# Thirteen held weight pieces, paired weight loads, one transposition and the expert tail reordered

## The edit

Five edits.

- **First turn of g at its own step's end.** `g_transposes(n, 0)` moves from step n+1 (between `hidden(n+1, 0)` and `hidden(n+1, 1)`) to the end of step n, behind `scores`. On ScalarE `gT_copy(n-1, 0)` moves ahead of `hidden_reads(n, 0)` in most steps.
- **Thirteen pieces held.** `early` grows from 9 to 13 quarters, which are loaded in steps 2 to 8. Room comes from a smaller DMA scratch (`dynamic_dma_scratch_size=1024`) and from `part` and `dT`, which become one buffer laid over `phi` in `cst`; `part_copy(n)` now also waits for `dk_psum` n, the transposition of the tile before.
- **Pairs.** The host lays w1 and w2 out by pairs of experts, so that one load brings two quarters with rows of 8 KB (1 MB); two pairs of places are not adjacent and take two loads of 512 KB (quarters 12 and 13, and 42 and 43). The ring has 44 places, 11 stages. The last stage comes in 4 loads of 512 KB with rows of 4 KB, first halves first.
- **Tail of TensorE.** Stage 8 goes ahead of the second `expert_turns`; `slot_rows(0)` goes into the middle of stage 13; `combine(0)` is cut in three, after stage 13, after stage 14 and after the first half of stage 15.
- **Banks.** `combine(1)` turns over seven PSUM banks and not five.

```diff
-        early = sb("early", [P, 9216])
+        early = sb("early", [P, 13312])
...
-        part = sb("part", [P, P])
-        dT = sb("dT", [P, P])
...
+        part = dT = cst[:, 2 * P:2 * P + KD * NS]
...
+        pairs = [in_early + QB * i for i in range(0, EARLY - 1, 2)]
+        pairs += [(in_early + QB * (EARLY - 1), in_att), in_att + QB]
+        for f in range(0, FC):
+            pairs += [in_hi + QB * 2 * f, in_lo + QB * 2 * f]
+        pairs += [in_att + QB * ATT, in_g, in_tmp, in_wout, in_wout + 2 * QB, (in_tmp + 2 * QB, in_wout + 7 * QB)]
+        RING = 2 * len(pairs)
+        STAGES = RING // 4
...
+            sp.wait_ge(sc_psum, N)
+            sp.dma_start(place(3, 1), w1[0, 3][:, QUARTER:2 * QUARTER]).then_inc(stage_ready[3], 16)
+            sp.wait_ge(o_psum, N)
+            sp.wait_ge(xT_psum, N)
+            load_pair(3, 1)
+            for f in range(FC):
+                sp.wait_ge(h_psum, (N - 1) * FC + f + 1)
+                load_pair(4 + f, 0)
+                load_pair(4 + f, 1)
+            load_pair(8, 0)
+            sp.wait_ge(slot_psum, N - 2)
+            load_pair(8, 1)
+            sp.wait_ge(g_done, N * FC)
+            load_pair(9, 0)
+            sp.wait_ge(si_psum, 1)
+            load_pair(9, 1)
+            sp.wait_ge(si_psum, 2)
+            load_pair(10, 0)
+            sp.wait_ge(si_psum, 4)
+            load_pair(10, 1)
+            for stage in range(STAGES, 15):
+                sp.wait_ge(stage_used, stage - STAGES + 1)
+                load_pair(stage, 0)
+                load_pair(stage, 1)
+            sp.wait_ge(stage_used, 15 - STAGES + 1)
             for part_of in range(2):
-                for c in range(4):
-                    if part_of == 0:
-                        sp.wait_ge(stage_used, (60 + c - RING) // 4 + 1)
-                    load_quarter(15, c, part_of)
+                for x in range(2):
+                    load_pair(15, x, part_of)
...
                 if n == 2:
                     pe.wait_ge(wp_sb, 1)
                     logits(*prev2)
-                if prev:
-                    g_transposes(*prev, 0)
...
                 if nxt2:
                     scores(*nxt2)
+                if here:
+                    g_transposes(*here, 0)
...
             expert_hidden(1, 2)
             expert_hidden(1, 3)
+            expert_out(8)
             expert_turns(1)
-            for stage in range(8, 13):
+            for stage in range(9, 13):
                 expert_out(stage)
+            expert_out(13, (0, 1))
             slot_rows(0)
-            expert_out(13)
-            combine(0)
+            expert_out(13, (2, 3))
+            combine(0, 0)
             expert_out(14)
-            expert_out(15)
+            combine(0, 1)
+            expert_out(15, (0, 1))
+            combine(0, 2)
+            expert_out(15, (2, 3))
             slot_rows(1)
-            combine(1)
+            for a in range(PAIRS // 4):
+                combine(1, a)
...
                 need(act, lT_psum, n)
+                need(act, dk_psum, n)
                 A(part[:, :], l_bank(n)[:, 0:P], ACT.Copy).then_inc(part_sb, 1)
```

More of the change, by code:

```diff
@@ L22, in build @@
     FT = F // P
-    E, _, _, FE = w1.shape
+    E, FE = 2 * w1.shape[0], w1.shape[3] // 2
     NS = 4 * E
@@ L103, in build, with place, landings @@
             "w_hi", "w_lo", "qT", "hs", "early", "g", "wout"))
-        EARLY, ATT, WF, LATE, LEFT_G, TMP = 9, 3, 16, 2, 2, 3
+        EARLY, ATT, WF, LATE, LEFT_G, TMP = 13, 3, 16, 2, 2, 3
         assert offset["x_hi"] >= in_att + ATT * QB and offset["hs"] >= in_att + (ATT + LATE) * QB
         assert offset["early"] >= in_tmp + TMP * QB and offset["wout"] >= in_early + EARLY * QB
[L107 to L119, removed]
+        pairs = [in_early + QB * i for i in range(0, EARLY - 1, 2)]
[5 more added lines that the diff above has]
+        STAGES = RING // 4
+        assert RING % 4 == 0
+        ring, ring_halves = [], []
+        for i, o in enumerate(pairs):
+            if isinstance(o, int):
+                t = nc.alloc_sbuf_tensor_at(f"place{i}", [P, 2 * QUARTER], f32, offset=o)
+                ring.append(t)
+                ring_halves.append([t[:, 0:QUARTER], t[:, QUARTER:2 * QUARTER]])
+            else:
+                ring.append(None)
+                ring_halves.append([nc.alloc_sbuf_tensor_at(f"place{i}_{x}", [P, QUARTER], f32, offset=o[x])[:, :]
+                                    for x in range(2)])
+        def place(stage, half):
+            return ring_halves[2 * (stage % STAGES) + half // 2][half % 2]
+        def landings(stage):
+            return sum(1 if ring[2 * (stage % STAGES) + x] else 2 for x in range(2))
         HC = DM // 2
@@ L142, in build @@
         sl = ps("sl", [P, 512])
-        o_bank = [at[:, 0, :], at[:, 1, :], gb[:, :], at[:, 2, :], sl[:, :]]
+        o_bank = [at[:, 0, :], at[:, 1, :], gb[:, :], at[:, 2, :], sl[:, :], hb[:, 0, :], hb[:, 1, :]]
+        o_banks = (5, 7)
         h_banks = [hb[:, 0:2, :], at[:, 0:2, :]]
@@ L247, in _, with load_pair @@
         def _(sp):
-            def load_quarter(stage, c, part=None):
-                dst = place(stage, c)[:, :]
+            def load_pair(stage, x, part=None):
                 i = stage - 8
[L252 to L256, removed]
+                src = w1[2 * (stage // 4) + x, stage % 4] if i < 0 else w2[i // 4, 2 * (i // 2 % 2) + x, i % 2]
+                at_once = ring[2 * (stage % STAGES) + x]
+                if part is None and at_once:
+                    sp.dma_start(at_once[:, :], src).then_inc(stage_ready[stage], 16)
+                    return
+                for half in (range(2) if part is None else (part,)):
+                    sp.dma_start(place(stage, 2 * x + half), src[:, QUARTER * half:QUARTER * half + QUARTER]
+                                 ).then_inc(last_ready if part else stage_ready[stage], 16)
             def load_qk(n):
@@ L285, in _ @@
                 load_v(n)
-                if n < 7:
-                    for i in range(2 * (n - 2), min(2 * n - 2, EARLY)):
-                        load_quarter(i // 4, i % 4)
+                if n < 2 + EARLY // 2:
+                    load_pair((n - 2) // 2, n % 2)
+                elif n == 2 + EARLY // 2:
+                    sp.dma_start(place(3, 0), w1[0, 3][:, 0:QUARTER]).then_inc(stage_ready[3], 16)
                 if n == 4:
@@ L593, in expert_hidden @@
                 stage = 4 * grp + kd
-                pe.wait_ge(stage_ready[stage], 64)
+                pe.wait_ge(stage_ready[stage], 16 * landings(stage))
                 for half in range(2):
@@ L620, in combine_turns, with expert_out @@
                 i.then_inc(cT_psum, 1)
-            def expert_out(stage):
+            def expert_out(stage, js=range(4)):
                 ch, grp, fth = (stage - 8) // 4, (stage - 8) // 2 % 2, stage % 2
                 cs = slice(HC * ch, HC * ch + HC)
-                pe.wait_ge(stage_ready[stage], 64)
-                for j in range(4):
+                if js[0] == 0:
+                    pe.wait_ge(stage_ready[stage], 32 if stage == 15 else 16 * landings(stage))
+                for j in js:
                     ft = 4 * fth + j
@@ L630, in expert_out @@
                     if stage == 15 and j == 2:
-                        pe.wait_ge(last_ready, 64)
+                        pe.wait_ge(last_ready, 32)
                     for c in range(4):
                         i = mm(y_bank[ch][grp][NS * c:NS * c + NS, 0:HC], hT[grp][:, ft, NS * c:NS * c + NS],
-                               place(stage, c)[:, HC * j:HC * j + HC], start=ft == 0, stop=ft == FET - 1)
-                i.then_inc(stage_used, 1)
+                               place(stage, c // 2 * 2 + j // 2)[:, HC * (2 * (c % 2) + j % 2):][:, 0:HC], start=ft == 0, stop=ft == FET - 1)
+                if js[-1] == 3:
+                    i.then_inc(stage_used, 1)
             def slot_rows(ch):
@@ L641, in slot_rows, with combine @@
                 mm(mb[:, cs], srep[:, :], so[:, cs], start=True, stop=True).then_inc(rep_psum, 1)
-            def combine(ch):
+            def combine(ch, a):
                 cs = slice(HC * ch, HC * ch + HC)
-                pe.wait_ge(s_kept, ch + 1)
-                if ch == 0:
+                if a == 0:
+                    pe.wait_ge(s_kept, ch + 1)
+                if ch == 0 and a == 0:
                     pe.wait_ge(hT_act, 2)
@@ L649, in combine @@
                     pe.wait_ge(cT_dve, 1)
[L650 to L664, removed]
+                nb = o_banks[ch]
+                for m in range(2):
+                    for r in range(4):
+                        j = 4 * a + r
+                        q = PAIRS * ch + (j - nb if j >= nb else -1)
+                        if m == 0 and q >= 0:
+                            pe.wait_ge((o_dve, o_act)[q % 2], q // 2 + 1)
+                        if m == 0 and q >= 1:
+                            pe.wait_ge((o_act, o_dve)[q % 2], (q + 1) // 2)
```

(21 more changed lines are left out.)

## What the kernel has to compute

```
attn  = chunked attention with 8 memory slots, 4 batches x 8 heads x 768 x 64   -> x [3072, 512]
h     = x @ w_in                      (512 -> 2048, w_in given)
g     = (a0 + a1 h + a2 h^2 + a3 h^3) / (1 + |b0||h| + |b1| h^2 + 1e-6)
y     = g @ w_out                     (2048 -> 512)
logits = y @ phi                      (512 -> 32 slots: 8 experts x 4)
d     = softmax(logits over the 3072 tokens);  slot_in = d.T @ y
per expert e: slot_out = relu(slot_in[e] @ w1[e]) @ w2[e]      (w1: 512 x 1024, w2: 1024 x 512)
out   = softmax(logits over the 32 slots) @ slot_out           [3072, 512]
```

## Baseline

| | us |
|---|---|
| median of 3 runs | 524.55 (524.44 to 525.28) |
| the profiled execution, its own time | 524.7 |
| its span in the trace | 522.9 |
| PE busy in the span | 505.4 (97%) |
| DVE busy | 439.8 (84%) |
| ACT busy | 399.3 (76%) |
| moved by DMA | 85.29 MB, mean 163 GB/s |

### Its profile

One profiled execution on the slowest core, in us unless ns is written; L12 is line 12 of the kernel. 1 busy time (PEld: TensorE's weight loads), 2 busy tenths in 40 slices (PEclk: granted clock), 3 DMA queues, 4 the chain that ended last, 5 costly groups with the idle time before them and its releaser, 6 DMA issues.

```text
span 522.9 us, 15793 instructions
## 1 busy us (share of the span) xinstructions
PE 505.4 (97%) x6568; PEld 380.8 (73%) x6568; DVE 439.8 (84%) x821; ACT 399.3 (76%) x776; POOL 0.2 (0%) x4
## 2 busy tenths in 40 slices
PE   7899999999999999999999999999999999999984
PEld 7667777877787787778777777877787787643442
DVE  5898999999999999999999999999999999751132
ACT  1878989888988988898888889888988988821122
POOL 0000000000000000000000000000000000000000
PEclk9999999999999999999999999999999999999998
DMA  8982275345113221312221231322113125999998
GB/s 338 419 347 102 84 263 199 119 172 182 43 62 104 60 85 62 104 43 72 92 81 65 61 105 44 96 68 79 68 61 103 47 79 207 414 408 410 409 404 363
DMA packets 23398, 85.29 MB, mean 163 GB/s; under 512 B 2592, under 2 KB 2720, under 8 KB 21408
## 3 DMA queue, kind: packets, MB, share of 16 engines
q1 hardware_dynamic: 23184, 84.09, 43.9%
q10 hardware_dynamic: 144, 0.20, 0.1%
HBM read 77.99 MB, written 6.29 MB: 161 GB/s over the span
## 4 chain that ended last, share of the span: by engine, by line
PE 90%; DMA 4%; ACT 2%; DVE 1%; SPq 1%; issue 1%; DVEq 0%; ACTq 0%
PE hb L407 18%; PE hb L409 17%; PE hb L408 17%; PE gb L337 9%; PE sl L454 4%; PE at L337 4%; PE mb L431 4%; PE at L384 3%; PE at L360 3%; DMA place<-w 2%; DMA g<-w_in 2%; PE at L597 1%; PE hb L597 1%; PE mb L439 1%; PE hb L343 1%; SPq L256 1%
## 5 line engine op out<-in xcount | busy, mean ns | idle before, releaser
L407 PE MATMUL hb<-w_hi,x_hi 128*128 128x512 f32 x384 | 162.8, 424 | 1.6 <-DVE x_lo L924 1.6
L409 PE MATMUL hb<-w_hi,x_lo 128*128 128x512 f32 x384 | 152.0, 396 | 0.0
L408 PE MATMUL hb<-w_lo,x_hi 128*128 128x512 f32 x384 | 151.5, 394 | 0.0
L716 ACT ACTIVATE hs<-hb 128x512 f32<-128x512 f32 x96 | 57.1, 595 | 48.3 <-PE hb L409 47.0
L409 PEld LDWEIGHTS hb<-w_hi,x_lo 128*128 128x128 f32 x384 | 72.3, 188 | 17.7
L407 PEld LDWEIGHTS hb<-w_hi,x_hi 128*128 128x128 f32 x384 | 72.3, 188 | 15.9 <-issue 2.0
L408 PEld LDWEIGHTS hb<-w_lo,x_hi 128*128 128x128 f32 x384 | 72.6, 189 | 11.8
L933 DVE SCALAR_TENSOR_TENSOR h<-h,few,ab 128x512 f32<-128x512 f32 x96 | 71.8, 748 | 10.6 <-ACT h L720 10.4
L938 DVE SCALAR_TENSOR_TENSOR tt<-tt,cst,hs 128x512 f32<-128x512 f32 x96 | 72.2, 752 | 3.4
L725 ACT ACTIVATE h<-h,few 128x512 f32<-128x512 f32 x96 | 70.2, 731 | 5.8 <-DVE h L933 4.4
L948 DVE SCALAR_TENSOR_TENSOR g<-tt,cst,h 128x512 f32<-128x512 f32 x96 | 71.5, 746 | 2.3 <-ACT h L729 0.2
(11 more groups left out here) (150 smaller groups left out, 539.8 us busy)
## 6 DMA issues: line engine op xcount, KB each, us to landing
place<-w SPq DMA_DIRECT2D x60, 512.0 KB, 9.3
v_in<-v_windows SPq DMA_DIRECT2D x24, 520.0 KB, 3.6
kw<-k_windows SPq DMA_DIRECT2D x24, 512.0 KB, 4.4
qT<-q_t SPq DMA_DIRECT2D x24, 256.0 KB, 2.8
wout<-w_out_t SPq DMA_DIRECT2D x4, 1024.0 KB, 15.2
wout<-w_out SPq DMA_DIRECT2D x4, 1024.0 KB, 7.8
g<-w_in SPq DMA_DIRECT2D x3, 1024.0 KB, 10.7
out_dram<-o_c SPq DMA_DIRECT2D x6, 512.0 KB, 4.6
```

Of the source, the lines that this page charges most:

```text
L407: mm(o, x_hi[:, p, xs], w_hi[:, f, kd, :], start=kd == 0, stop=False)
L408: mm(o, x_hi[:, p, xs], w_lo[:, f, kd, :], start=False, stop=False)
L409: i = mm(o, x_lo[:, p, xs], w_hi[:, f, kd, :], start=False, stop=kd == KD - 1)
```

## Measured

New time over old: 0.9897, so faster.

The changed kernel takes 519.53 us (519.27 to 519.57) against 524.87 of the kernel before in the same comparison: ratio 0.9897, 95% interval 0.9880 to 0.9914, 5.3 us less. The profiled execution took 519.27 us, its span 517.5. The forecast was 518.0 (518.1 for a profiled execution), so 1.2 us of the reckoned 6.6 did not come in the profile, 1.5 in the medians.

The account below looks back on a forecast made before the run. TensorE was taken to bound the main loop and the DMA engines the tail. From the profiled 524.7 us, -0.8 (turn of g), -5.1 (pieces held), -1.4 (rows) and +0.7 (end) gave 518.1, median 518.0; range 516.4 to 520.0.

Parts of the forecast that it names:

- rival A: Kernel's end: copies and bank waits of the cut `combine(0)` set the end, chain 2 us longer than reckoned, 520.0 us; chance 0.12.
- Step 1: Main loop: moving the first turn of g gains 0.06 us a step, so the saturated DMA stretch starts 0.8 us earlier.
- Step 2: Loads behind the first gate: 16 quarters in place instead of 12, 2.10 MB less to load there, -5.1 us.
- term 2: The -5.1 us for four quarters (2.10 MB at 410 GB/s) already in place when the first gate opens.
- term 5: The +0.7 us at the end: DMA without work before half 1's stores because TensorE trails its weights; bounds 0 and +2.0.
- Step 3: Loads of the saturated stretch: rows of 8 KB run at 420 GB/s against 410, in all -1.4 us, bounds 0 and -2.5.
- Step 4: Gates on SP's load queue: they open before DMA runs dry, slack 1.4 us at `si_psum` and 2.2 at `stage_used`; no term.
- Step 5: Kernel's end: TensorE's second half of stage 15 starts about 2.0 us after its weights, DMA idles 0.7 us, +0.7 us.
- B: Loads of the saturated stretch: row size gives nothing, 410 GB/s either way, 518.7 us; chance 0.09.
- C: Load queue: a gate runs it dry at `si_psum`, DMA idles about 1 us, 519.1 us; chance 0.07.
- D: Main loop: the moved turn of g stalls each step; at 0.35 us a step 526.5 us, slower; chance 0.03.
- E: Better than forecast: the step gains 0.12 us and TensorE's tail is in time, 516.4 us; chance 0.09.

## Afterwards

### Why the prediction was right, and where it was off

The time lies in the range, 1.5 us above its likeliest value. It lies outside the stretch that had a chance of 0.60 (517.2 to 518.8), in the part of the range that was there for rival A, with a chance of 0.12. By the prediction's own signs its mechanism failed in the tail: it was to be wrong if the saturated stretch had gaps, and there are two, of which it had reckoned with one, of 0.7 us.

**Step 1** held: 18.09 us a step; the first gate's load issued at 436.49 (436.6 reckoned), and the turn alone gives 0.7 us. Over the main loop the steps are 0.05 us shorter each.

**Step 2** was right as transfer time and wrong as time. With the four pieces taken back, 5 us of transfer return and 2.6 us of time. In the sum both are in: term 2 was -5.1 and term 5 was to give back what TensorE cannot follow. That the sum came out near owes something to luck: taken out alone, the pieces are worth 2.6 us and not 5.1, and the tail's order 2.3 where 0.7 had been named. Nor do the parts add up: 0.7 (the turn), 2.6, 0.6 (the rows) and 2.3 make 6.2 us, and the whole change gives 5.3.

**Step 3** held in size: 417 against 406 GB/s on the same kernel, where 420 and 410 had been read; against the kernel before (409 in that stretch) it is 1.0 us and not 1.3. 0.6 us of 1.4 reach the time. The Trainium skill's page "DMA: Bandwidth & Descriptors" (section "Why small descriptors are slow") would give an estimate of 1.2% between rows of 4 and 8 KB by its overhead per packet (the prediction's 1.1% is rounded down). The measured 2.7% is larger, so it does not agree in size, though the measured step may hold an effect of the load's size too. The prediction also set 358 GB/s from that page against this trace. By the same page of the Trainium skill that is the share of a core when both cores of a memory domain stream. Here one core runs, so 410 GB/s and more do not speak against it.

**Step 4** held: no gate ran the queue dry, DMA's share is 1.01 from 444 to 498.

**Step 5** failed in size. It named the mechanism, TensorE later than its weights and a dip in DMA near 507, but put it at +0.7 us. Its own figures do not quite give that: 500.0 + 3.1 / 0.41 is 507.6 and not 507.3, so the dip would have been 0.4 us. Reckoned were 484.0 for the end of the hidden stages, 502.4 for the second half of stage 15, 503.5 for DVE's sum, 507.1 for the first store of half 1; measured are 484.24, 502.89, 504.37 and 507.99. So 0.2 us of the drain's 1.3 did not arrive, 0.3 came in the matmuls and bank waits, and 0.4 in DVE, whose two last copies of half 0 (1.29 us) and the first half of the sum stand in front of the second: that queue I had named and not added up. From the store on, 3.1 MB at 404 GB/s took 7.8 us and not 7.5. 0.9 + 0.3 is the 1.2 us missing in the profile. The loads were not late: they ended by 499.7, where 500.0 had been reckoned. Of the terms, it is the one of step 5: +0.7 should have been +1.9.

Rival A was thus the true one in kind, at a smaller price than I gave it: it decides already at the forecast's own numbers, not 2 us later. That the loads no longer set the end is shown twice, by half of four stages' bytes taken away for nothing, and by the store of half 1 plus a constant: span less that issue is 9.5 us in the changed kernel (517.5 - 507.99), in the one with the old tail (519.9 - 510.40), with earlier thirds (516.8 - 507.34) and with thirteen pieces alone (521.0 - 511.47), and 9.7 with four pieces late. In the kernel before it is 10.5 (522.9 - 512.45), there DMA was behind, and 10.6 with the last third behind stage 15, for the same reason. B, C and D fell with steps 3, 4 and 1. E fell with step 5: TensorE's tail was not in time.

What stays open: how much could still be had in front of 484 us, where TensorE goes through the drain and the hidden stages in one chain; nothing was tried there. Open too is what each part of the tail's new order gives, and whether the rate comes from the rows or from the size of a load.

### What to carry to other kernels

When a transfer-bound tail is shortened, write down the compute chain behind it with its own start time before crediting the bytes; here 5.1 us of transfer were worth 2.3 to 2.6 us of time, and the order of the compute tail another 2.3. The event to follow is the first store of the last batch of output, as long as no earlier store is still in its way: an earlier first store of all, or a full DMA queue, brings nothing by itself. And where one engine both finishes old output and starts new (DVE's copies ahead of its sum), add its queue up instruction by instruction.

### What the runs showed of the hardware

- Loads of 1 MB with rows of 8 KB against loads of 512 KB with rows of 4 KB, HBM to SBUF on one queue: 417 and 406 GB/s in the same stretch of 54 us. The other kernels of this case bear it out: in that stretch those that load everything with rows of 8 KB have 414 to 419 GB/s, those with rows of 4 KB 406 to 409.
- Loads reach the DMA engines 0.8 to 0.9 us after their issue, stores too: the first load behind the gate, issued at 437.43 in the kernel before, finds the engines at 0 until 438.30, and the first store of half 1, issued at 507.99 in the changed kernel, ends the hole of 0.11 at 508.8.
- TensorE's granted clock is 0.69 in the mean of the last 7.8 us. In pieces of 0.5 us it is 1.00 (2.4 GHz) until 511.5 and 0.50 (1.2 GHz) from 512.0 on; the last matmuls start at 510.02, about 1.5 us before it falls, so none ran at the lower level and it costs nothing here.
